# Later experts' weights issued among the record loads, one more tile's logits on TensorE, and routing steps placed between dot products, in an attention and two-stage expert kernel

**Profile.** One profiled execution on the slowest core, in us unless ns is written; L12 is line 12 of the kernel. 1 busy time (PEld: TensorE's weight loads), 2 busy tenths in 40 slices (PEclk: granted clock), 3 DMA queues, 4 the chain that ended last, 5 costly groups with the idle time before them and its releaser, 6 DMA issues.

```text
span 729.9 us, 14825 instructions
## 1 busy us (share of the span) xinstructions
PE 658.3 (90%) x4233; PEld 533.0 (73%) x4234; DVE 457.5 (63%) x1071; ACT 324.5 (44%) x698; POOL 222.8 (31%) x306
## 2 busy tenths in 40 slices
PE   2999999999899999999999787339999997999993
PEld 2888888887788888878787566227887875878772
DVE  5798898986359889899998935025222267363221
ACT  2677777776244444443444431034222256253120
POOL 3666667663003132212352523101111111111111
PEclk9999999999999999999999799759999999999998
DMA  5233443331201010100140221156111148340110
GB/s 159 75 105 110 126 121 103 99 87 43 116 29 59 29 57 29 57 31 29 58 160 29 73 87 29 32 173 217 43 43 43 43 160 274 121 156 29 43 44 23
DMA packets 33574, 61.01 MB, mean 84 GB/s; under 512 B 9713, under 2 KB 10865, under 8 KB 33410
## 3 DMA queue, kind: packets, MB, share of 16 engines
q1 hardware_dynamic: 29602, 50.06, 21.7%
q0 software_dynamic: 3936, 10.51, 4.4%
HBM read 47.24 MB, written 13.84 MB: 84 GB/s over the span
## 4 chain that ended last, share of the span: by engine, by line
PE 71%; DVE 11%; issue 4%; DMA 4%; SPq 4%; ACT 3%; POOL 1%; DVEq 0%; ACTq 0%; POOLq 0%
PE OE L1459 12%; PE HE L1459 11%; PE H L1356 11%; PE OUT L1366 8%; PE ring L1270 7%; PE O L1285 7%; PE S L1259 6%; DVE dot L958 4%; DMA raw<-in_w 3%; PE S L1252 2%; PE HTP L1453 2%; SPq L317 2%; PE TR L1386 2%; SPq L427 2%; ACT wx L689 1%
## 5 line engine op out<-in xcount | busy, mean ns | idle before, releaser
L1459 PE MATMUL OE<-wx,t_hi 128*128 (+1 forms) x320 | 104.6, 408 | 8.5 <-DVE t_lo L1143 6.9
L1459 PE MATMUL HE<-wx,x_hi 128*128 (+1 forms) x320 | 104.4, 408 | 1.1 <-DVE x_lo L1138 0.8
L498 POOL TENSOR_SCALAR prob<-prob,rinv 128x512 f32<-128x512 f32 (+2 forms) x144 | 84.3, 605 | 61.5 <-DVE rinv L851 61.5
L1366 PE MATMUL OUT<-wx,t_hi 128*128 128x512 f32 x288 | 93.0, 405 | 5.9 <-DVE t_lo L948 5.9
L958 DVE SCALAR_TENSOR_TENSOR dot<-x,emb_b 128x512 bf16<-128x512 f32 x128 | 94.4, 790 | 0.0
L605 ACT ACTIVATE prob<-S,nmax 128x512 f32<-128x512 f32 (+2 forms) x144 | 77.9, 561 | 33.2 <-DVE nmax L843 33.2
L1356 PE MATMUL H<-wx,x_hi 128*128 128x512 f32 x288 | 82.4, 408 | 2.2 <-DVE x_lo L918 1.9
L1124 DVE TENSOR_TENSOR wx<-raw,wx 128x1024 f32 (+1 forms) x40 | 47.9, 1222 | 48.4 <-ACT wx L689 40.3
L843 DVE TENSOR_REDUCE nmax<-S 128x1 f32<-128x512 f32 (+2 forms) x144 | 65.8, 510 | 12.8 <-PE S L1262 11.6
L1459 PEld LDWEIGHTS OE<-wx,t_hi 128*128 128x128 f32 x320 | 57.9, 191 | 20.2 <-issue 8.3
L1459 PEld LDWEIGHTS HE<-wx,x_hi 128*128 128x128 f32 x320 | 58.0, 190 | 18.3 <-issue 7.7
(11 more groups left out here) (198 smaller groups left out, 1187.2 us busy)
## 6 DMA issues: line engine op xcount, KB each, us to landing
raw<-in_w SPq DMA_DIRECT2D x40, 512.0 KB, 4.4
k_raw<-in_kT SPq DMA_DIRECT2D x16, 288.0 KB, 3.2
x_rows<-x SPq DMA_DIRECT2D x18, 256.0 KB, 2.3
vm<-in_v_main SPq DMA_DIRECT2D x16, 256.0 KB, 2.5
wraw<-in_w_moe SPq DMA_DIRECT2D x16, 256.0 KB, 3.2
x_rows_ahead<-x SPq DMA_DIRECT2D x14, 256.0 KB, 2.1
q_raw<-in_qT SPq DMA_DIRECT2D x16, 144.0 KB, 3.0
q_raw<-in_qT SPq DMA_DIRECT2D x16, 128.0 KB, 2.8
```

What stands on the lines that cost most here:

```text
L498: nc.gpsimd.tensor_scalar(p, p, rinv[:, r:r + 1], 1.0, ALU.mult, ALU.mult).then_inc(norm_done, 1)
L1366: last = T.matmul(OUT[:], x[:, k, :], w[:, 2 * KD + k, :], start=(k == 0 and n == 0), stop=(k == KF - 1 and n == 2))
L1459: mm = T.matmul(to, x[:, k, :], wx[:, bass.ds(par, 1), part, chunk, :].rearrange("p o n -> p (o n)"), start=(first and n == 0), stop=(last ...
```

**Timings so far.**

| | before |
|---|---|
| median of 3 runs | 731.27 us (728.58 to 731.49) |
| the profiled execution, its own time | 731.86 us |
| span of its profile | 729.9 us |
| mean granted TensorE clock | 0.967 |
| TensorE matmul busy | 658.3 us, 90% of the span |
| VectorE busy | 457.5 us, 63% |
| ScalarE busy | 324.5 us, 44% |
| GpSimd busy | 222.8 us, 31% |
| DMA | 61.01 MB, mean 84 GB/s |

**Task.**

```python
# attention: 4 x 8 heads, 576 x 64, causal by blocks of 64; its output is x (2304 x 512)
h = x @ w_in                                  # 512 -> 1024
e = exp(h - max(h)); solu = h * e / sum(e)
x = (layernorm(solu) * g_ln) @ w_out          # 1024 -> 512
# eight experts, one for each token
xn, en = x / (norm(x) + 1e-6), expert_emb / (norm(expert_emb) + 1e-6)
logits = xn @ en.T / tau
expert_idx = argmax(logits, axis=1)
gate_w = softmax(logits)[arange(N), expert_idx]
for e in range(8):
    mask = expert_idx == e
    out[mask] = gate_w[mask, None] * (maximum(x[mask] @ w1[e], 0) @ w2[e])
```

**Modification.** The SyncE queue loads slot 2's records from the chosen expert's region before the tables are there; then slot 3's records, four weight pairs of the second expert, the records of slots 4 and up, the other four pairs, and then the later experts by their order. The tables hold the experts by order, and a count of them. The chosen expert's pairs 4 to 7 are issued ahead of the wait for batch 1's scattered records. Tile 15's logits move from VectorE's dot products to TensorE (with its transposes, and a copy on ScalarE). The steps of batches 0 and 1 are spread between the dot products of a tile, and the order of steps, splits and products around tiles 16 and 17 and slot 0 is another. The first thirteen table steps (`slots_of`) stand ahead of slot 0's scaling of rows.

```diff
-COL = dict(n_slots=0, eorder=E, expert=2 * E, order=3 * E, spar=3 * E + SLOTS, split=3 * E + 2 * SLOTS,
-           row0=3 * E + 3 * SLOTS, used=3 * E + 3 * SLOTS + SCOLS)
+COL = dict(expert=0, order=E, spar=E + SLOTS, split=E + 2 * SLOTS, row0=E + 3 * SLOTS,
+           used=E + 3 * SLOTS + SCOLS, orders=E + 3 * SLOTS + SCOLS + 1)
...
-STAR_TILES, MORE_TILES, ROWED = 8, 14, 16
+STAR_TILES, MORE_TILES, ROWED = 8, 14, 15
-ONEHOT, DEST, SHIFTED, GATED, STAR, LOGITS, TABLES = (5, 34, 54), (11, 43, 63), (14, 37, 57), (17, 46, 66), 22, 48, 98
+ONEHOT, DEST, SHIFTED, GATED, STAR, LOGITS, TABLES = (5, 34, 55), (11, 40, 64), (14, 43, 58), (17, 47, 67), 22, (44, 49), 100
...
@@ -432,25 +432,31 @@
             sp.wait_ge(s_rv, STAR)
             expert = sp.value_load(star_i[0:1, 0:1], min_val=0, max_val=E - 1)
             load_pairs(expert, 1, range(4))
-            store_rows(MORE_TILES, 0)
             sp.wait_ge(s_rec[0], 16 * STAR_TILES)
             load_records(0, expert * REGION + P, ld_rec[0])
+            store_rows(MORE_TILES, 0)
             store_rows(MORE_TILES + 1, 1)
+            load_pairs(expert, 1, (4,))
             store_rows(MORE_TILES + 2, 0)
-            load_pairs(expert, 1, range(4, 6))
+            load_pairs(expert, 1, range(5, SPLITS))
             sp.wait_ge(s_rec[1], 16 * (MORE_TILES - STAR_TILES))
             load_records(1, expert * REGION + 2 * P, ld_rec[1])
-            load_pairs(expert, 1, range(6, SPLITS))
             store_rows(TILES - 1, 1)
+            sp.wait_ge(s_rec[2], 16 * (TILES - MORE_TILES))
+            load_records(2, expert * REGION + 3 * P, ld_rec[2])
             sp.wait_ge(s_rv, TABLES)
-            sp.wait_ge(s_rec[2], 16 * (TILES - MORE_TILES))
-            for s in range(AHEAD, SCOLS):
-                load_records(s, entry(sp, "row0", s, 0, RECORDS - P), ld_rec[min(s, 4)])
-            with sp.Fori(1, E) as n:
-                expert = entry(sp, "expert", n, 0, E - 1)
-                n_slots = entry(sp, "n_slots", expert, 0, TILES + AHEAD)
-                with sp.If(n_slots > 0):
-                    load_pairs(expert, entry(sp, "eorder", expert, 1, E), range(SPLITS))
+            load_records(3, entry(sp, "row0", 3, 0, RECORDS - P), ld_rec[3])
+            orders = entry(sp, "orders", 0, 1, E)
+            expert = entry(sp, "expert", 1, 0, E - 1)
+            with sp.If(orders > 1):
+                load_pairs(expert, 2, range(4))
+            for s in range(4, SCOLS):
+                load_records(s, entry(sp, "row0", s, 0, RECORDS - P), ld_rec[4])
+            with sp.If(orders > 1):
+                load_pairs(expert, 2, range(4, SPLITS))
+            with sp.Fori(2, E) as n:
+                with sp.If(n < orders):
+                    load_pairs(entry(sp, "expert", n, 0, E - 1), n + 1, range(SPLITS))
...
-                act.wait_ge(lg_out, t + 1)
+                act.wait_ge(lg_out, min(t, ROWED + 1) + 1 if type(t) is int else t + 1)
...
             dense_body(14, 0)
             dense_body(15, 1)
             rows_out(15, 1)
-            gate_exps(1)
+            x2T_out(15)
+            t_hi_out(16)
             act.wait_ge(st_lo, TILES)
             split_hi(0, star_set, (0,))
-            t_hi_out(16)
             chain(17, 1, lambda: split_hi(0, star_set, (1, 2)))
+            gate_exps(1)
             rows_out(16, 0)
             x2T_out(16)
             t_hi_out(17)
             act.wait_ge(xt_ready, 1)
             nc.scalar.activation(x_hi[:].rearrange("p k j -> p (k j)"), XTP0, ACT.Copy).then_inc(xt_hi, 1)
-            split_hi(0, star_set, (3, 4))
+            split_hi(0, star_set, (3, 4, 5))
...
+            def begin(ins):
+                steps[0] += 1
+                ins.then_inc(s_rv, 1)
+
+            def settle():
+                dve.wait_ge(s_rv, steps[0])
...
-                step(V.tensor_reduce(rs[:, 3, a:b], logits[:, a:b, :], AX.X, ALU.max))
+                settle()
+                begin(V.tensor_reduce(rs[:, 3, a:b], logits[:, a:b, :], AX.X, ALU.max))
+                yield
...
+            def slots_of():
+
+                settle()
...
-                step(V.tensor_tensor(order, ranks, busy, ALU.add), lag=1)
+                step(V.tensor_tensor(order, ranks, busy, ALU.add))
+
+            def tables():
 
...
-                step(V.tensor_copy(tabf[:, 0:E], n_sl), lag=1)
+                step(V.scalar_tensor_tensor(size, iota_e[:], float(E), busy, ALU.add, ALU.mult), lag=1)
+                step(V.scalar_tensor_tensor(before[:, 1], over_mid(order, E), -float(E + 1), over_last(iota_e[:], E), ALU.add,
+                                            ALU.is_equal), lag=1)
...
-                step(V.tensor_scalar(tabf[:, COL["expert"]:COL["order"]], iota_e[:], star_e, float(3 * E), ALU.add, ALU.add),
-                     lag=1)
+                step(V.tensor_tensor(before[:, 1], before[:, 1], over_mid(size, E), ALU.mult), lag=1)
                 step(V.scalar_tensor_tensor(s_split, of_slot, most, spl[:], ALU.is_lt, ALU.mult), lag=1)
-                step(V.tensor_copy(tabf[:, COL["eorder"]:COL["expert"]], order), lag=1)
-                step(V.tensor_reduce(tabf[:, COL["used"]:TABLE], n_sl, AX.X, ALU.add))
+                step(V.tensor_reduce(tabf[:, COL["expert"]:COL["order"]], before[:, 1], AX.X, ALU.add), lag=1)
+                step(V.tensor_copy(tabf[:, COL["orders"]:TABLE], most), lag=1)
+                step(V.tensor_reduce(tabf[:, COL["used"]:COL["orders"]], n_sl, AX.X, ALU.add))
...
-            def dense_body(t, u, first=False, ahead=True, between=None):
+            def all_of(parts):
+                for _ in parts:
+                    pass
+
+            def dense_body(t, u, first=False, ahead=True, beside=None):
...
                 def rest():
-                    dots(t - 1, 1 - u, range(1, E))
-                    if between:
-                        between()
+                    for e in range(1, E):
+                        dots(t - 1, 1 - u, (e,))
+                        if beside:
+                            next(beside, None)
...
-            dense_body(9, 1, between=lambda: best_of(0))
-            dense_body(10, 0, between=lambda: rank(0, base0))
-            dense_body(11, 1, between=lambda: shifted(0))
+            dense_body(9, 1, beside=best_of(0))
+            dense_body(10, 0, beside=rank(0, base0))
+            dense_body(11, 1, beside=shifted(0))
 
             def star_chosen():
-                gates(0)
-                choose_star()
-
-            dense_body(12, 0, between=star_chosen)
-            dense_body(13, 1, between=star_first)
+                yield from gates(0)
+                yield from choose_star()
+
+            choosing = star_chosen()
+            dense_body(12, 0, beside=choosing)
+            all_of(choosing)
+            dense_body(13, 1, beside=star_first())
             dense_body(14, 0)
-
-            def experts_next():
-                best_of(1)
-                shifted(1)
-
-            def ranks_next():
-                rank(1, last_of(0))
-                gates(1)
-                step(V.tensor_tensor(base, last_of(1), floor, ALU.max))
+            dense_body(15, 1, beside=best_of(1))
 
             star_set = slice(1, 2)
-            dense_body(15, 1, between=experts_next)
-            dense_body(16, 0, ahead=False, between=ranks_next)
-            split_lo(0, star_set, (0, 1))
+
+            def last_chain():
+                all_of(shifted(1))
+
+            t_lo_out(16)
+            row_max(17, 1)
+            all_of(rank(1, last_of(0)))
+            chain(17, 1, last_chain)
+            split_lo(0, star_set, (0,))
+            logits_out(15)
+            all_of(gates(1))
+            settle()
+            step(V.tensor_tensor(base, last_of(1), floor, ALU.max))
+            split_lo(0, star_set, (1, 2))
             t_lo_out(17)
             xt_lo_out(0, XTP0)
             logits_out(16)
-            assert steps[0] == LOGITS, steps
-            split_lo(0, star_set, range(2, 6))
+            split_lo(0, star_set, range(3, 7))
             logits_out(17)
-            best_of(2)
+            all_of(best_of(2))
             ht_lo_out(0, 0)
-            shifted(2)
-            rank(2, base)
+            all_of(shifted(2))
+            all_of(rank(2, base))
             ht_lo_out(0, 1)
-            gates(2)
-            split_lo(0, star_set, (6, 7))
+            all_of(gates(2))
+            split_lo(0, star_set, (7,))
+            slots_of()
             xt_lo_out(1)
             y_out(0)
             tables()
...
-                pe.wait_ge(s_rv, DEST[1] if t == ROWED else LOGITS)
+                pe.wait_ge(s_rv, DEST[1] if t == ROWED else LOGITS[t - ROWED - 1])
...
-            dense_body(16, 0, before=lambda: counts(1))
+            first_product(17, 1, (0, 1))
+            counts(1)
+            pe.wait_ge(t_lo_done, 2 * 16)
+            x2_transposed(15, 1)
+            ln_transposed(16, 0)
+            first_product(17, 1, (2,))
```

(188 more changed lines are left out.)

**Estimate beforehand.** Bounds: the third slot's stall behind record loads and VectorE at the dense stage's end. Gains of 9 us (dense tail), 1 (tile 11) and 7 (stretch to the fourth slot) sum to 17 us: 714.5 us predicted, between 706 and 724.

**After the run.** New time over old: 0.9696, so faster.

| | before | after |
|---|---|---|
| median | 731.38 us (728.58 to 732.34, 4 runs) | 708.97 us (706.92 to 709.21, 4 runs) |
| ratio, with 95% interval | | 0.9696 (0.9673 to 0.9719) |
| the profiled execution, its own time | 731.86 us | 709.21 us |
| span of its profile | 729.9 us | 707.5 us |
| mean granted TensorE clock | 0.967 | 0.973 |

What follows compares the result with a forecast made beforehand.

Steps and rivals of the forecast that it cites:

- The dense tail: End of the dense stage, where engines wait for VectorE: 5.1 us of dot products leave it, first scaled rows 9 us earlier.
- The weights ahead of the records: Third slot: four weight issues (2.32 us) go ahead of the records; the 22.3 us stall doesn't vanish, VectorE awaiting the last record.
- The sum for that stretch: First scaled rows to the fourth slot's products: 45.6 us after, against 54.3 before; 7 us left after the fourth slot's wait.
- The fourth slot then waits some 2 us for the third expert's first pair: Fourth slot of the experts: a new wait of some 2 us for weights, leaving a 7 us gain.
- tile 11: Dense stage: a shorter wait in this tile gives 1 us.
- Pairs 5 to 7 no longer wait for the scatter: Dense tail: these weight pairs are freed from waiting for batch 1's scatter, part of the 9 us there.
- All of that passes on: The whole 9 us gained at the first scaled rows reaches later slots, because the tables start the record loads.
- The way to the other side: One-hot wait in tile 17's first product and a moved record wait return everything, branches add 3 us: 734 us; slower 0.03.

**Why the prediction was nearly right, and where it fell short.**

The main cause of the 22.4 us is a pair of waits that were cut independently. The dense tail and slot 0 became 12.0 us shorter, since less stood on VectorE ahead of the waits of ScalarE and TensorE. The stretch from slot 0's scaled rows to the fourth slot became 10.5 us shorter, mostly since the second expert's first weights are issued ahead of the long series of record loads: that order alone is worth 5.5 to 6.1 us of the stretch. The other 4 us weren't tried alone; the record loads begin 5.8 us after slot 0's scaled rows instead of 7.7, since table steps moved ahead, and one of them, 1.1 us, moved out of the series.

- **The weights ahead of the records.** The prediction said that the 22.3 us stall at the third slot's ReLU would shrink, not vanish, since the same slot's VectorE work waits for the last record load. It did: the stall is 14.0 us, and VectorE's index copy waits 14.92 us for the record loads. Putting the four pairs back behind the records brought a ReLU wait of 20.2 us and 713.65 us instead of 708.97; the new order alone on the old kernel gave 725.08 instead of 731.38. With six record loads fewer their series was 6.4 us shorter, and so was that stretch.
- **The sum for that stretch** was 45.6 us, from slot 0's scaled rows to the fourth slot's products. Measured: 43.8 (429.49 to 473.28), against 54.3 before. The 1.8 us are spread: 5.8 to the first record load, where about 6 was counted; 27.1 for 25 records, against 27.3; 3.5 for the pairs and the entries and branches around them, against 4.3; 1.6 for the landing, against 2; 5.8 for the rest of the slot, against 6.
- **"The fourth slot then waits some 2 us for the third expert's first pair": this step failed.** The pair was issued at 472.51, its split began at 475.32 and the fourth slot's ReLU at 476.87, and TensorE went on with the transposes at 477.52, where its last product had begun at 477.17. The slot took 12.97 us (473.28 to 486.25), against 13.11 before. I had placed the split of the second expert's fifth pair, which frees the buffer for that load, at about the fourth slot's beginning; it ended at 472.3, 1 us ahead of it.
- **The dense tail was mis-sized:** 9 us, and 1 more for tile 11, where 12.0 were measured. Put back one at a time on the changed kernel, tile 15's dot products cost 6.2 us, the steps behind the dots 3.0 us, and the late pairs 6 and 7 2.9 us. By their profiles slot 0's rows moved 4.3, 2.3 and 2.4 us; the 2.3 is 3.9 without a difference of clock at the dense stage's start, ahead of what was changed. The prediction had counted 5.1 us of dots as busy time of one engine; in the new order they also hold up ScalarE by 4.42 us and, through it, TensorE by 5.72 us. The steps between the dots took ScalarE's wait in tile 11 from 4.46 to 1.73 us. The three prices add up to 12.1 us by the medians and 10.6 by the profiles, but each was taken with the rest of the change in place, and they need not add up. What the reordering around tiles 16 and 17 is worth stays open, as it wasn't tried alone. Part of the 12.0 us came through the clock: the last tile's output product, the same instructions, took 8.0 us before, behind a wait of 2.87 us, and 7.2 us after, behind one of 1.04; in the profile of the kernel with the four pairs put back behind the records, whose clock stayed at 1.00 there, it took 5.6.
- **"Pairs 5 to 7 no longer wait for the scatter"** misread the kernel before: there pairs 4 and 5 were issued from 412.37 us, ahead of the wait for the scatter, and only pairs 6 and 7 behind it, at 425.64. Only those two were put back in the run that cost 2.9 us.
- **"All of that passes on"** held: with the tail slowed in three ways the next stretch stayed at 44.5 to 45.9 us, against 44.7. The tables start the record loads, so what comes earlier at slot 0 comes earlier in the third slot too.
- **The way to the other side** (TensorE waits for one-hot rows inside tile 17's first product, the record wait is merely moved) didn't come: the first wait was 0.67 us, and the stall of 22.3 us came back as one of 14.0.
- **Not in the sum:** 1.2 us ahead of the dense stage that no part of the diff explains, and 1.3 us given back after the fourth slot. One later slot, where the weights of two experts are split in successive slots, shows it: 18.6 us from one slot's scaled rows to the next, against 17.0 before and 12.6 in most slots. TensorE's waits don't explain it, 3.3 us there against 4.0 before; the granted clock in that slot was 0.82 against 1.00.

The Trainium skill, Trainium Kernel Development and Optimization, Key Constraints, says that issuing DMAs from several engines saves only the issue time of the sequencer, since the transfers share the same DMA engines. Here the issue time is what the rest of the stall waits for: with six loads fewer the series was 6.4 us shorter, and so was the stretch. No run here issued record loads from another engine.

**What to carry to other kernels.**

When one queue carries many small loads and a few large ones, find who waits for each; a series of 24 loads at 1.08 us is 26 us for whatever stands behind it, and putting the large ones first only helps as far as nobody waits for the last small one. Before calling a wait removed, look for the next wait in the same slot on every engine, and size the gain by that one. Small steps on one engine that release another are worth placing by who waits for them: spread between long operations they cost VectorE the same here (450.5 us busy, against 452.1 with the steps behind the dots) and gave 3 us.

**What the runs showed of the hardware.**

**A data-dependent load is costly to issue, not to move.** The chain of waits of the changed kernel, 428 to 475 us, in order of time (start, us, piece):

```profile
459.05 0.33 SPq L427
459.43 0.27 SPq L317
460.15 0.33 SPq L427
461.24 0.33 SPq L427
...
465.59 1.68 DMA perm<-slot_records
```

Of 1.08 us from one load to the next the DMA instruction takes 0.33 us and the read of the table entry 0.27 us; the rest is register work and gaps between them. Each load moves 1 KB and landed 1.7 to 2.2 us after its issue, and only the last one's 1.7 us is on the path. The Trainium skill, DMA: Bandwidth & Descriptors, Anatomy of one DMA — SWDGE (gpsimd) path, gives about 2.0 us as the fixed cost of one DMA, mostly the confirmation of the write; the 1.7 to 2.2 us of these loads from SyncE's queue are of that size.

**The granted clock is not the same in two profiles of like work.** Busy times by stretch of the changed kernel, and then of the one with the pairs behind the records, whose work is the same here, at the start of the dense stage and at its end (us, busy times of PE, PEld, DVE, ACT and POOL, granted clock, DMA share, GB/s):

```profile
190.00:202.00 12.00, 10.40 (x43) 8.40 (x43) 5.11 (x11) 4.25 (x8) 1.68 (x2) 0.86 0.01 1
405.00:415.00 10.00, 9.10 (x33) 7.30 (x34) 5.70 (x8) 4.55 (x7) 6.04 (x8) 0.83 0.69 182
```

```profile
190.00:202.00 12.00, 10.08 (x49) 8.17 (x48) 6.44 (x12) 4.97 (x9) 1.69 (x2) 1.00 0.00 1
405.00:415.00 10.00, 10.00 (x46) 8.21 (x47) 4.65 (x6) 5.08 (x9) 6.58 (x7) 1.00 0.78 149
```

In both kernels TensorE had waited 1.9 us for low parts at the first place and 1.0 us at the second, but the clock fell in the changed kernel only. From the first row maximum to the second it took 12.0 us there against 10.4, and for the last tile's output product 7.2 against 5.6. These are the 3.3 us by which slot 0's rows came later there, counted from the dense start. The kernel before lost the same 1.6 us at the first place (12.0 us). Differences of 3 us in this kernel need the stretch that they stand in, or several runs. After the third slot's stall TensorE began at the lower of its two levels (1.2 and 2.4 GHz): the granted clock was 0.85 in the 15 us after the 22.3 us stall of before (486.4 to 501.4), and 0.90 in the 15 us after the 14.0 us stall (469.1 to 484.1).
